# Decayed state as stationary columns of the score matmuls, with the last 48 keys scored apart

## What was changed

For tiles 4 and later a stationary operand of 176 columns per pair of heads is built in a free part of `x_mid`: ScalarE copies the scaled keys into it and VectorE writes the decayed state among them. `score_later` uses columns 48 to 175 of it (80 keys and 48 columns of the state) against all 128 queries. `score_late` multiplies the first 48 columns (the remaining keys) by the last 48 queries and writes to a third bank. VectorE masks the two banks and then overwrites the state's rows of the masks' output by the masked late scores. `attend` accumulates values times masked scores onto the state's rows of the score banks, even heads in one bank and odd heads in the other; the odd heads use values in a permuted order, which are loaded beside the others (`v_in` has twice the columns). `add_up` and `update_state` of a tile move to the step in which the next tile is scored, `turn_keys` and `copy_keys` move one step later. The output is split by halves of the partitions.

```diff
...
...
-IN_W = SLOT_W + DM
+IN_W = SLOT_W + DM + DM // 2
+
+
+LATE = HD
+EARLY = TILE - LATE
+STAT_W = TILE + LATE
 ALL_STORED = 16 * KT * NBLK
 PAD_W = 2 * KT * P
 
...
-    return t + 1 if t < BATCH - 1 else BATCH - 1 + KT + 2 * (t - BATCH + 1)
+    return t + 1 if t < BATCH - 1 else BATCH - 1 + KT + 4 * (t - BATCH + 1)
+
+
+def masks_of(t):
+
+    return 2 * (t + 1) if t < BATCH else 2 * BATCH + 4 * (t - BATCH + 1)
 
 
 def tail_turns(t):
...
-        decayed = sb("decayed", [ROWS, 2, PAIRS, HD])
...
         x_flat = x_mid[:, :, :].rearrange("p a b -> p (a b)")
+
+        causal_odd = x_mid[:, KT - 1, NBLK * BLK - TILE:]
         out_stage = inputs[:, 0, 0:KT * BLK].rearrange("p (a b) -> p a b", a=KT)
 
         h_ps = [pb(f"h_ps{i}") for i in range(2)]
...
             return pairs(slot(t)[0:ROWS, PAIRS * TILE:KQ_W])
 
         def values(t):
-            return inputs[:, t % 2, SLOT_W:IN_W]
+            return inputs[:, t % 2, SLOT_W:SLOT_W + DM]
 
         def first_values(t):
 
 
             return first_v[:, 1, t, :].rearrange("p (a b c d) -> p a b c d", a=2, b=KT, c=2)
+
+        def stationary(t):
+
+
+
+            return pairs(x_mid[0:ROWS, t % 2, (NBLK - 2) * BLK:(NBLK - 2) * BLK + PAIRS * STAT_W])
+
+        def placed_state(t, half):
+            first = LATE + HALF * half
+            return stationary(t)[half_rows(half), :, first:first + HD]
+
+        def late_scores(half):
+            return pairs(att_ps[2][half_rows(half), PAIRS * HD:PAIRS * (HD + LATE)])
+
+        def permuted_values(t, j):
+
+            return inputs[:, t % 2, SLOT_W + DM + j * HD:SLOT_W + DM + (j + 1) * HD]
+
+        def outputs(t, half):
+            return pairs(att_ps[half][half_rows(half), :])
 
         def banks(t):
 
...
...
                     return
                 if BATCH + 2 <= t < TILES - BATCH + 2:
                     sp.wait_ge(u_made, t - 1)
-                sp.dma_start(values(t), v_in[t - BATCH, :, :]).then_inc(v_loaded[slot_of(t)], 16)
+                sp.dma_start(inputs[:, t % 2, SLOT_W:IN_W], v_in[t - BATCH, :, :]).then_inc(v_loaded[slot_of(t)], 16)
 
             def load_w(n):
                 kind, g = W_ORDER[n % len(W_ORDER)]
...
                                     pattern=[[1, TILE]], channel_multiplier=1).then_inc(init_pool, 1)
             pool.wait_ge(init_pool, 4)
 
+            nc.gpsimd.memset(causal_odd, 1.0).then_inc(odd_ready, 1)
...
+            pool.wait_ge(odd_ready, 5)
+
             def scale_keys(t):
                 if t < len(kq_loaded):
                     pool.wait_ge(kq_loaded[t], 16)
...
                     y = banks(t)[0][:, 0:KT * TILE].rearrange("p (a b) -> p a b", a=KT)
                     nc.scalar.activation(x_cols(t, 0), y, ACT.Copy).then_inc(x_hi, 1)
                     return
-                y = pairs(banks(t)[0][0:ROWS, :])
                 past(act, tails_moved[t % 2], 16 * TAIL_MOVES * tail_turns(t - 2))
-                nc.scalar.activation(tails[:, t % 2, 0, :], y[:, TAIL, :], ACT.Copy).then_inc(x_hi, 1)
-                nc.scalar.activation(x_cols(t, 0)[0:ROWS], y[:, 0:TAIL, :], ACT.Copy).then_inc(x_hi, 1)
+                for half in range(2):
+                    rows = half_rows(half)
+                    nc.scalar.activation(tails[rows, t % 2, 0, :], outputs(t, half)[:, TAIL, :], ACT.Copy).then_inc(x_hi, 1)
+                    nc.scalar.activation(x_cols(t, 0)[rows], outputs(t, half)[:, 0:TAIL, :], ACT.Copy).then_inc(x_hi, 1)
+
+            def place_keys(t):
+                act.wait_ge(k_scaled, t + 1)
+                act.wait_ge(scored, 2 * (t - 1 if t > BATCH + 1 else BATCH))
+                late, middle, last = slice(0, LATE), slice(LATE, LATE + HALF), slice(LATE + HALF, TILE)
+                even, odd = half_rows(0), half_rows(1)
+                st = stationary(t)
+                nc.scalar.activation(st[:, :, late], keys(t)[:, :, late], ACT.Copy).then_inc(keys_placed, 1)
+                nc.scalar.activation(st[:, :, HD + LATE + HALF:], keys(t)[:, :, last], ACT.Copy).then_inc(keys_placed, 1)
+                nc.scalar.activation(st[even, :, LATE + HD:LATE + HD + HALF], keys(t)[even, :, middle], ACT.Copy).then_inc(keys_placed, 1)
+                nc.scalar.activation(st[odd, :, middle], keys(t)[odd, :, middle], ACT.Copy).then_inc(keys_placed, 1)
 
             def first_state(t):
                 act.wait_ge(u_made, t + 1)
...
                     evacuate(n - 1)
                 if g == FLAG_AT:
                     load_flag("act", act)
-                for t in tiles_at(g, 0):
+                for t in tiles_at(g, -1):
+                    place_keys(t)
+                for t in tiles_at(g, 1):
                     if t < TILES - BATCH:
                         copy_keys(t)
-                for t in tiles_at(g, 1):
                     x_high(t)
                 if g - (STEPS - FT) in W2_AT:
                     split_w(len(W_ORDER) + W2_AT[g - (STEPS - FT)])
...
                 dve.wait_ge(to_token_made, t + 1)
                 nc.vector.tensor_tensor(queries(t), queries(t), to_token(t)[:, :, 0:TILE], ALU.mult).then_inc(q_scaled, 1)
 
-            def decay_state(t):
-                past(dve, y_made, t if t > BATCH else 0)
+            def place_state(t):
                 dve.wait_ge(from_end_made, t + 1)
                 dve.wait_ge(state_made, 2 * (t - BATCH + 1))
-                past(dve, state_made, 2 * t if BATCH < t <= TILES - BATCH else 0)
+                if t > BATCH + 1:
+                    dve.wait_ge(scored, 2 * (t - 1))
+                    past(dve, state_made, 2 * (t - 1) if t <= TILES - BATCH + 1 else 0)
                 for half in range(2):
                     rows = half_rows(half)
                     whole = from_end(t)[rows, :, TILE:REV]
-                    nc.vector.tensor_tensor(decayed[rows, half, :, :], state[rows, t % BATCH, :, :],
-                                            whole.broadcast_to([HD, PAIRS, HD]), ALU.mult).then_inc(state_decayed, 1)
+                    nc.vector.tensor_tensor(placed_state(t, half), state[rows, t % BATCH, :, :],
+                                            whole.broadcast_to([HD, PAIRS, HD]), ALU.mult).then_inc(state_placed, 1)
 
             def mask(t):
                 for half in range(2):
                     dve.wait_ge(scored, 2 * t + half + 1)
-                    past(dve, y_made, t if t >= BATCH else t - 1)
+                    past(dve, y_made, t - 1)
                     nc.vector.tensor_tensor(masked_of(t)[:, half, :, :], pairs(banks(t)[half][:, :]),
                                             causal[:, :].unsqueeze(1).broadcast_to([P, PAIRS, TILE]), ALU.mult).then_inc(masked, 1)
 
+            def mask_later(t):
+                if t == BATCH:
+                    dve.wait_ge(odd_ready, 5)
+                dve.wait_ge(y_made, t)
+                for half, allowed in enumerate((causal[:, :], causal_odd)):
+                    dve.wait_ge(scored, 2 * t + half + 1)
+                    nc.vector.tensor_tensor(masked_t[:, half, :, :], pairs(att_ps[half][:, :]),
+                                            allowed.unsqueeze(1).broadcast_to([P, PAIRS, TILE]), ALU.mult).then_inc(masked, 1)
+                dve.wait_ge(late_scored, t - BATCH + 1)
+                for half, allowed in enumerate((causal[:, :], causal_odd)):
+                    rows = half_rows(half)
+                    dve.wait_ge(masked, masks_of(t) - 3 + half)
+                    nc.vector.tensor_tensor(masked_t[rows, half, :, EARLY:TILE], late_scores(half),
+                                            allowed[rows, EARLY:TILE].unsqueeze(1).broadcast_to([HD, PAIRS, LATE]),
+                                            ALU.mult).then_inc(masked, 1)
+
             def x_low(t):
-                dve.wait_ge(x_hi, hi_parts(t))
                 if t < BATCH:
+                    dve.wait_ge(x_hi, hi_parts(t))
                     y = banks(t)[0][:, 0:KT * TILE].rearrange("p (a b) -> p a b", a=KT)
                     nc.vector.tensor_tensor(x_cols(t, 1), y, x_cols(t, 0).bitcast(F32), ALU.subtract).then_inc(x_lo, 1)
                     return
-                y = pairs(banks(t)[0][0:ROWS, :])
-                nc.vector.tensor_tensor(tails[:, t % 2, 1, :], y[:, TAIL, :], tails[:, t % 2, 0, :].bitcast(F32),
-                                        ALU.subtract).then_inc(x_lo, 1)
-                nc.vector.tensor_tensor(x_cols(t, 1)[0:ROWS], y[:, 0:TAIL, :], x_cols(t, 0)[0:ROWS].bitcast(F32),
-                                        ALU.subtract).then_inc(x_lo, 1)
+                for half in range(2):
+                    rows = half_rows(half)
+                    dve.wait_ge(x_hi, hi_parts(t) - 2 + 2 * half)
+                    nc.vector.tensor_tensor(tails[rows, t % 2, 1, :], outputs(t, half)[:, TAIL, :],
+                                            tails[rows, t % 2, 0, :].bitcast(F32), ALU.subtract).then_inc(x_lo, 1)
```

(88 more changed lines are left out.)

## What the kernel has to compute

```python
for t in range(S):
    state = alpha[:, :, t, :, None] * state + einsum('bhd,bhe->bhde', k[:, :, t], v[:, :, t])
    y[:, :, t] = einsum('bhd,bhde->bhe', q[:, :, t], state)
x = y.transpose(0, 2, 1, 3).reshape(B * S, H * D)
h = x @ w_in;   x = (h * clip(h + 3, 0, 6) / 6) @ w_out      # first MLP
h = x @ w_in2;  result = (max(h, 0) ** 2) @ w_out2           # second MLP
```

## The kernel as it stood

| | |
|---|---|
| time, median of 3 runs | 895.9 us (895.8 to 895.98) |
| profiled execution: own time | 895.64 us |
| profiled execution: span | 893.9 us |
| granted TensorE clock, mean | 1.000 |
| TensorE matmul busy | 886.8 us, 99% |
| VectorE busy | 317.0 us, 35% |
| ScalarE busy | 336.9 us, 38% |
| GpSimd busy | 309.0 us, 35% |
| chain that ended last | PE 97%, DMA 1% |

### Its profile

The page is one execution under the profiler, slowest core; times in us unless marked ns, Lnnn a source line. Parts: engine busy times, 40 slices in busy tenths (PEclk is TensorE's granted clock), DMA queues, the critical chain, the costliest instruction groups (busy, mean ns, idle before and its releaser), DMA issues.

```text
span 893.9 us, 12710 instructions
## 1 busy us (share of the span) xinstructions
PE 886.8 (99%) x5032; PEld 733.9 (82%) x5032; DVE 317.0 (35%) x502; ACT 336.9 (38%) x602; POOL 309.0 (35%) x244
## 2 busy tenths in 40 slices
PE   8999999999999999999999999999999999999998
PEld 7888888888888888888888888888888888888886
DVE  8765445345435443452133431221221211211211
ACT  4654343333333333433344543332423332433332
POOL 2653333343324333432333333232323232333332
PEclk9999999999999999999999999999999999999999
DMA  9521111111210211110023200000000000000000
GB/s 356 228 94 54 49 50 50 53 46 50 98 50 18 81 50 49 49 50 10 28 79 106 71 1 0 36 1 1 36 1 1 36 1 0 36 1 1 36 0 36
DMA packets 19964, 44.53 MB, mean 50 GB/s; under 512 B 3264, under 2 KB 9664, under 8 KB 19904
## 3 DMA queue, kind: packets, MB, share of 16 engines
q1 hardware_dynamic: 19904, 43.71, 14.0%
HBM read 37.01 MB, written 4.72 MB: 47 GB/s over the span
## 4 chain that ended last, share of the span: by engine, by line
PE 97%; DMA 1%; ACT 0%; SPq 0%; issue 0%; ACTq 0%
PE h_ps L825 45%; PE o_ps L838 44%; PE att_ps L738 3%; PE att_ps L775 2%; PE att_ps L778 2%; DMA w_in_raw<-w_in 1%; PE att_ps L748 1%; PE att_ps L795 1%; SPq L289 0%; PE h_ps L759 0%; ACT k_tok L422 0%; PE att_ps L759 0%; SPq L295 0%; SPq L291 0%; ACT squares L410 0%
## 5 line engine op out<-in xcount | busy, mean ns | idle before, releaser
L383 POOL TENSOR_TENSOR g_parts<-h_act,g_parts 128x512 fp32r<-128x512 f32 x192 | 252.6, 1316 | 561.8 <-ACT g_parts L461 561.8
L838 PE MATMUL o_ps<-g_parts,w_out_hi 128*128 128x512 f32 x1152 | 327.3, 389 | 0.0
L825 PE MATMUL h_ps<-x_parts,w_in_hi 128*128 128x512 f32 x1152 | 297.6, 394 | 0.0
L838 PEld LDWEIGHTS o_ps<-g_parts,w_out_hi 128*128 128x128 f32 x1152 | 216.4, 188 | 44.8
L825 PEld LDWEIGHTS h_ps<-x_parts,w_in_hi 128*128 128x128 f32 x1152 | 213.2, 188 | 44.5 <-issue 0.7
L461 ACT ACTIVATE g_parts<-h_act 128x512 fp32r<-128x512 f32 x192 | 121.3, 632 | 263.5 <-PE o_ps L838 236.7
L627 DVE SCALAR_TENSOR_TENSOR h_act<-h_ps,h_gate 128x512 f32<-128x512 f32 x96 | 66.4, 691 | 290.5 <-ACT h_gate L456 290.5
L838 PE MATMUL o_ps<-g_parts,w_out_lo 128*128 128x512 f32 x576 | 165.7, 389 | 0.0
L825 PE MATMUL h_ps<-x_parts,w_in_lo 128*128 128x512 f32 x576 | 161.9, 390 | 0.0
L624 DVE SCALAR_TENSOR_TENSOR h_act<-h_gate,h_ps 128x512 f32<-128x512 f32 x96 | 65.5, 682 | 177.7 <-ACT h_gate L453 177.7
L825 PEld LDWEIGHTS h_ps<-x_parts,w_in_lo 128*128 128x128 f32 x576 | 108.1, 188 | 22.7
(11 more groups left out here) (104 smaller groups left out, 383.1 us busy)
## 6 DMA issues: line engine op xcount, KB each, us to landing
inputs<-att_in SPq DMA_DIRECT2D x20, 770.0 KB, 4.5
w_in_raw<-w_in SPq DMA_DIRECT2D x8, 768.0 KB, 8.1
w_out_raw<-w_out SPq DMA_DIRECT2D x8, 768.0 KB, 8.7
result<-inputs SPq DMA_DIRECT2D x18, 256.0 KB, 2.3
inputs<-v_in SPq DMA_DIRECT2D x20, 192.0 KB, 4.6
x_parts<-tails SPq DMA_DIRECT2D x120, 16.0 KB, 2.2
x_mid<-att_in SPq DMA_DIRECT2D x2, 770.0 KB, 8.8
first_v<-v_first SPq DMA_DIRECT2D x4, 384.0 KB, 9.9
```

The source lines that it names most:

```text
L383: nc.gpsimd.tensor_tensor(g_parts[:, g % 2, 1, :], h_act[:, g % 2, :], g_parts[:, g % 2, 0, :].bitcast(F32), ALU.subtract).then_inc(g_lo, 1)
L825: last = nc.tensor.matmul(h_ps[g % 2][:, :], w[:, m, cols], x_parts[:, n % 2, part, m, :], start=m == 0 and i == 0, stop=m == KT - 1 and i ...
L838: return nc.tensor.matmul(o_ps[m][:, :], w[:, f, m * P:(m + 1) * P], g_parts[:, g % 2, part, :], start=f == 0 and w is w_out_hi and part = ...
```

## A guess before measuring

The prediction took TensorE, busy for 99% of the span, to bound the kernel, so matmul passes per tile count. It summed 895.9 - 8.4 (20 tiles at about -0.42) + 0.5 for small stalls = 888.0 us, range 885.0 to 892.0.

## Measured

Run time stayed within half a per cent, down by 0.37%.

| | before | changed |
|---|---|---|
| time, median of 6 runs each, one chip | 895.8 us | 892.54 us |
| ratio to before | 1 | 0.9963 (95% interval 0.9951 to 0.9976) |
| span of the profiled execution | 893.9 us | 890.5 us |
| granted TensorE clock, mean | 1.000 | 1.000 |
| VectorE busy | 317.0 us | 358.2 us |

The kernel became 3.3 us faster; 7.9 us had been forecast. Run again later, the changed kernel took 892.43 us against 895.58 us (medians of five and nine runs).

What follows compares the result with a forecast made beforehand.

Steps and rivals of the forecast that it cites:

- faster by over 0.2%: Whole kernel: the outcome of a gain above 0.2% got a chance of 0.87; within 0.2% got 0.05, slower 0.08.
- eight decayed-state matmuls go and eight small late scores come: TensorE, 20 later tiles: 0.88 us removed, 0.36 to 0.53 us added, net about -0.42 us per tile, -8.4 us in all.
- sized by the sum's 0.36 to 0.53 us: Late scores on TensorE: taken to cost as the sum's sixteen passes, 0.36 us in the chain, 0.53 us in the timeline.
- the transposes and the sum only change place: TensorE's chain in a tile: moving these two groups was given no cost in the net per tile.
- Small stalls: Crowded first block and larger value loads: 0.5 us added to the forecast time.
- the wait behind the scores, at the masks: VectorE's late masks and state update: would end near 42.7 us, transposes need them at 44.53 us, some 1.8 us slack.
- the way in which I had thought the kernel could become slower: Score, sum, late score and masks miss their slot: TensorE waits about 0.9 us every tile, 906 us; slower had chance 0.08.

## Looking back

### Why the prediction was wrong

The kernel became 3.3 us faster (895.8 to 892.54 us), where 888.0 us had been forecast, with a range from 885 to 892. That it would be faster by over 0.2% was right; the size was not. **Main cause:** the change moves a tile's sum from behind attend to behind the scores of the next tile, and its transposes from behind the scores to ahead of attend, and I had counted both moves as free. Made alone in the kernel before, with the same matmuls, they cost 3.46 us (898.97 against 895.51 us). Most of it is the sum's place: with the sum behind attend again the changed kernel's lead grew by 0.35 us a tile instead of 0.20, with the transposes also right ahead of the MLP matmuls by another 0.03.

**Why the moves cost.** TensorE pays when the shape of the array tile changes. Before, a period had four changes: MLP to scores (row halves), scores to transposes (full array, shared with the MLP), MLP to attend and sum (column halves, shared), and back. The moves tear the pair of attend and sum apart (the transposes still stand beside MLP matmuls): there are now changes for scores, sum and return, and again for attend and return, five in all, and the late scores (quarters) add one more. Small matmuls added behind MLP steps gave the prices: a pair of column halves costs 0.09 us behind its like and 0.22 to 0.25 us behind row halves, a change of 0.13 to 0.16 us; a trip from the MLP to narrow shapes and back costs 0.36 us beside the passes, small matmuls on the full array 0.05 us. A wait that had long been met added nothing. One more change and the 0.03 us of the transposes' place make 0.16 to 0.19 us a tile, where the moves alone cost 0.20. The Trainium skill, "TensorEngine Tiling (Array Packing)", section "Key Properties", says that changing the tiling mode, and not just the tile, drains the engine. This trace agrees in that each change costs time, at the prices above; the drain itself does not show in it.

**The gain of the idea itself was sized right.** The step that eight decayed-state matmuls go and eight small late scores come, for 0.42 us less a tile, holds: in the last four tiles, where nothing is moved, the period fell from 15.68 to 15.28 us, 0.40 us. The late scores cost 0.49 us, where 0.88 - 0.42 leaves 0.46 for them. They were sized by the sum's 0.36 to 0.53 us, and that range held, though the reason was not seen: sixteen passes take 0.36 us behind their like, so about 0.13 us of the 0.49 is an estimate of their change of shape. Leaving them out made the kernel 10.55 us faster, where 20 x 0.49 is 9.8.

**The failed step** is the sentence "the transposes and the sum only change place". The sum takes 0.36 us in the chain behind attend and 0.49 us behind scores; the MLP matmuls behind the transposes take 2.09 us, behind the sum or the late scores 2.27; only the transposes themselves got cheaper, from 0.53 us behind scores to 0.39 behind the MLP. In the 16 tiles that have a sum the lead over the kernel before grew by 0.20 us a tile instead of 0.40, which is 3.2 us in all. The clue was in the profile of before: the first MLP group took 2.09 us where transposes stood ahead of it and 2.26 us where narrow matmuls did. I took the sizes of pieces from the chain and did not ask what stood ahead of each.

**Small stalls** were a term of 0.5 us and measured 1.02 us: the scores of tiles 4, 6 and 7 waited 0.64, 0.20 and 0.18 us for the decayed state. The state stood in VectorE's queue behind a weight split of 1.75 to 2.42 us, and each of these three times its two operations took 1.83 or 1.84 us while a GpSimd operation ran, where with none beside them they take 0.73. The 1.1 us between is more than any of the three waits, so by this estimate the waits needed both. Placed one step earlier, it made the gaps vanish, and the kernel took 891.19 us, 4.32 us under the kernel before instead of 3.3. I had looked for the wait behind the scores, at the masks; the four masks and the state's update never held TensorE up. The new wait was ahead of them. Nor did TensorE wait in every tile, the way in which I had thought the kernel could become slower.

**The terms put together:** -20 x 0.40 + 16 x 0.20 + 1.0 = -3.8 us. TensorE's last matmul ends 3.66 us earlier than before (886.71 against 890.37 us), the span is 3.4 us shorter and the time 3.3 us. So about 0.3 us was lost behind the last matmul, in the output's way out; why is open.

**Where the lost gain was to be had back.** With the sum behind attend again (its results in the halves of the score banks that attend leaves free), the state placed early, and the transfers of the tails issued ahead of the load of the values, the kernel took 888.97 us; with the transposes also right ahead of the MLP 887.96 us, 7.7 us under the kernel before. The first of these edits by itself gave only 0.5 us of the 2.3 that the sum's place is worth: the waits at the scores of tiles 6 and 7 grew by 0.31 us, and the load of the values waited longer, so that the tails behind it in the queue held up the next block of the MLP by 1.14 us.

### What to carry to other kernels

On TensorE, count not only passes but changes between full array, row halves, column halves and quarters: here 0.13 to 0.16 us from one narrow shape to another, and 0.36 us for a trip from wide matmuls and back against 0.05 us for full-array work. Before an operation is called "only moved", look in the chain at what stood ahead of it and behind it, and compare the same group behind different neighbours. And when an operation is moved later, look at every queue that waits for it: here a load waited for the sum, and transfers that had nothing to do with it stood behind the load.

### What the hardware showed that I had not expected

- A pair of full-array float32 matmuls with 48 moving columns took 0.45 us, a pair of column halves with the same moving columns 0.09 us, and one of row halves with 128 stationary columns 0.23 us. With 48 moving columns passes of 128 stationary columns follow each other 0.11 us apart on the full array, and the halves run two at a time (their passes start 6 or 7 ns apart in the trace), two such passes side by side taking 0.11 us with 128 stationary columns and 0.045 with 48. No run changed the stationary columns alone.
- Two VectorE operations on 48 x 192 elements that read only SBUF took 1.83 us in the changed kernel at 37.43 us, and 3.13 us in the kernel that places the state early, while GpSimd was working on its own operands. It is not their reading from SBUF alone: in the kernel before, the same multiplication into another tile, with no GpSimd operation beside it, took 0.73 us for two (median 354 ns for one of 40), as much as the state's update of the same size, which reads PSUM. In the chain this cost nothing once it stood early enough.
